# Attention, routing and two expert layers on one core: the expert choice and two weight subtractions in other steps of a group

## The diff under test

In every group but the first:

- `choose` of the group before moves from step 2 to step 1, and waits for one step's logits less. TensorE gets a wait in step 2: its logits go into the bank that `choose` reads, so it waits for the first two operations of `choose`.
- the low part of expert 0 moves from step 1 to step 2.
- the low part of expert 1 moves from step 3 to step 0 of the next group; the last one comes behind the loop, ahead of the last group's `choose`.
- `counts` stays in step 2 and `slots` in step 3.

```diff
+            def first_weights_low(e, c):
+                dve.wait_ge(s_hi, 2 * c + e + 1)
+                cols = bass.ds(WN // CH * c, WN // CH)
+                dve.tensor_tensor(W_low[e][:, cols], W_raw[e][:, cols],
+                                  W_high[e][:, cols], ALU.subtract).then_inc(s_lo, 1)
+
...
-                        if b == 2 and not start:
+                        if b == 1 and not start:
                             choose(c - 1, g + 1)
                         if b == 3 and not start:
                             if first > 0:
                                 dve.wait_ge(s_scat[B - 1], 16 * c - 16)
                             slots(c - 1)
-                        if b % 2 == 1:
-                            e = b // 2
-                            dve.wait_ge(s_hi, 2 * c + e + 1)
-                            cols = bass.ds(WN // CH * c, WN // CH)
-                            dve.tensor_tensor(W_low[e][:, cols], W_raw[e][:, cols],
-                                              W_high[e][:, cols], ALU.subtract).then_inc(s_lo, 1)
+                        if b == 2:
+                            first_weights_low(0, c)
+                        if b == 0 and not start:
+                            first_weights_low(1, c - 1)
                         dve.wait_ge(s_y, g + 1)
                         dve.wait_ge(s_dgv, g + 1)
...
                         own_sums(g + 2)
+            first_weights_low(1, CH - 1)
             dve.wait_ge(s_lo, 2 * CH)
             dve.sem_inc(s_we, 2)
...
                             pe.wait_ge(s_emb_ok, 1)
 
 
+                        if b == 2 and not start:
+
+                            pe.wait_ge(s_ch, 4 * (c - 1) + 2)
                         logits(g)
                         x_transposes(g, (half + (b - 1) // B) % 2, (b - 1) % B)
```

## The program it belongs to

```python
def _attn_ref(r, k, v, w, u):            # 4 batches, 8 heads, 768 tokens, 48 wide
    ...
    for t in range(S):
        kt, vt, rt = (k[:, :, t], v[:, :, t], r[:, :, t])
        cur = np.einsum('bhd,bhe->bhde', u[None] * kt, vt)
        y[:, :, t] = np.einsum('bhd,bhde->bhe', rt, state + cur)
        state = w[None, :, :, None] * state + np.einsum('bhd,bhe->bhde', kt, vt)

def _moe_ref(x, expert_emb, tau, w1, w2):
    ...
    logits = xn @ en.T / tau
    expert_idx = np.argmax(logits, axis=1)
    ...
    for e in range(E):
        mask = expert_idx == e
        h = np.maximum(x[mask] @ w1[e], 0.0)
        out[mask] = gate_w[mask, None] * (h @ w2[e])

def _moe2_ref(x, w_gate, w_val, w_out, rms_g):
    rms = np.sqrt(np.mean(x * x, axis=-1, keepdims=True) + 1e-06)
    xn = x / rms * rms_g
    g = xn @ w_gate
    silu = g * (1.0 / (1.0 + np.exp(-g)))
    return (silu * (xn @ w_val) @ w_out)
```

## The kernel as it stood

| | |
|---|---|
| time, median of 3 runs | 961.85 us (946.92 to 966.79) |
| the profiled execution: time, span | 949.55 us, 947.9 us |
| TensorE (PE) busy over the span | 904.8 us, 95% |
| VectorE (DVE) busy over the span | 477.0 us, 50% |
| VectorE busy from 100 to 150 us, from 150 to 200 us | 44.17 us, 42.99 us |
| GpSimd (POOL) busy in these two | 39.22 us, 38.05 us |
| granted TensorE clock in these two, and from 250 to 400 us | 0.93, 0.89; 1.00 |
| `W_low` in step 1 (at 149.63 us), in step 3 (at 137.91 us) | 2.01 us, 1.21 us |
| `choose`, from 128.83 us to the end of `oh` at 130.77 us | 1.94 us |
| `RT` of the last group's step 3 ends, `slots` starts | 190.8 us |
| VectorE's last sum of the attention ends; `choose` of the last group starts | 195.8 us; 197.56 us |

### Profiler output for the unedited kernel

How to read it: one execution, slowest core, us unless ns; L and a number is a source line. 1 busy time by engine, 2 the same in 40 slices (tenths; PEclk the granted TensorE clock), 3 DMA queues, 4 the chain that set the end, 5 groups by cost and what they waited for, 6 DMA issues and landing times.

```text
span 947.9 us, 15511 instructions
## 1 busy us (share of the span) xinstructions
PE 904.8 (95%) x5282; PEld 811.8 (86%) x5283; DVE 477.0 (50%) x907; ACT 274.8 (29%) x561; POOL 328.9 (35%) x281
## 2 busy tenths in 40 slices
PE   6899999949999999999989999999999999999997
PEld 6898899947888888888868898898898898899886
DVE  7588898873355556554435504614613622631530
ACT  1132332312232323324234224314313413422220
POOL 5378677746757638366700010010000000001001
PEclk9799999978999999999989999999999999999999
DMA  7156444446558629467710100100000100000000
GB/s 286 52 200 221 145 139 163 141 142 227 150 184 285 230 88 327 149 204 259 216 43 1 34 34 0 33 25 8 33 17 17 33 17 17 0 8 25 1 1 34
DMA packets 44430, 99.29 MB, mean 105 GB/s; under 512 B 8040, under 2 KB 26768, under 8 KB 44400
## 3 DMA queue, kind: packets, MB, share of 16 engines
q0 software_dynamic: 19920, 56.07, 17.7%
q1 hardware_dynamic: 20016, 36.75, 12.4%
q10 hardware_dynamic: 4464, 6.10, 2.0%
HBM read 82.55 MB, written 16.34 MB: 104 GB/s over the span
## 4 chain that ended last, share of the span: by engine, by line
issue 42%; PE 40%; DVE 9%; DMA 3%; POOL 3%; ACT 1%; SPq 1%; ACTq 0%; DVEq 0%; POOLq 0%
PE bank L1149 11%; PE bank L1016 6%; PE bank L1017 6%; PE bank L1018 6%; POOL out L545 2%; PE bank L1156 2%; PE bank L1117 2%; DVE RT L719 2%; PE bank L1089 2%; PE bank L1114 1%; DMA y_sorted<-y_out 1%; DVE As L794 1%; PE bank L1108 1%; DMA W_raw<-in_moe_w 1%; PE bank L1131 1%
## 5 line engine op out<-in xcount | busy, mean ns | idle before, releaser
L545 POOL DMA_INDIRECT out<-Ob,tok_u x24 | 23.1, 964 | 446.9 <-ACT Ob L663 446.9
L1016 PE MATMUL bank<-XFH,GU_high 128*128 128x512 f32 x432 | 169.6, 393 | 2.9 <-DVE XFL L961 2.9
L1017 PE MATMUL bank<-XFL,GU_high 128*128 128x512 f32 x432 | 169.4, 392 | 0.0
L1018 PE MATMUL bank<-XFH,GU_low 128*128 128x512 f32 x432 | 169.3, 392 | 0.0
L988 DVE TENSOR_TENSOR tt<-bank,hf 128x512 f32<-128x512 f32 x72 | 49.7, 691 | 145.2 <-ACT hf L649 145.2
L1016 PEld LDWEIGHTS bank<-XFH,GU_high 128*128 128x128 f32 x432 | 81.8, 189 | 20.1 <-DVE XFL L961 3.2
L1016 PE MATMUL bank<-WOH,HTH 128*128 128x384 f32 x288 | 98.2, 341 | 0.0
L1018 PE MATMUL bank<-WOH,HTL 128*128 128x384 f32 x288 | 96.6, 335 | 0.0
L1018 PEld LDWEIGHTS bank<-XFH,GU_low 128*128 128x128 f32 x432 | 81.8, 189 | 17.1
L1017 PE MATMUL bank<-WOL,HTH 128*128 128x384 f32 x288 | 96.4, 335 | 0.0
L1017 PEld LDWEIGHTS bank<-XFL,GU_high 128*128 128x128 f32 x432 | 81.8, 189 | 16.9
(11 more groups left out here) (208 smaller groups left out, 1772.4 us busy)
## 6 DMA issues: line engine op xcount, KB each, us to landing
tok<-in_rkv SPq DMA_DIRECT2D x26, 576.0 KB, 4.0
W_raw<-in_moe_w POOLq DMA_DIRECT2D x12, 768.0 KB, 13.1
W_high<-in_moe_w POOLq DMA_DIRECT2D x12, 768.0 KB, 14.3
Rt<-in_r_t SPq DMA_DIRECT2D x26, 256.0 KB, 4.3
W_raw<-in_moe_w POOLq DMA_DIRECT2D x6, 1024.0 KB, 7.3
W_high<-in_moe_w POOLq DMA_DIRECT2D x6, 1024.0 KB, 9.6
xr<-x_sorted SPq DMA_DIRECT2D x28, 192.0 KB
y_sorted<-y_out ACTq DMA_DIRECT2D x27, 192.0 KB, 2.0
```

The costliest lines, as they stand in the source:

```text
L545: pool.indirect_dma_start(out=out, out_offset=bass.IndirectOffsetOnAxis(ap=tok_u[:, t:t + 1], axis=0), in_=Ob[:, t % 2, :], in_offset=None ...
L1016: pe.matmul(dst, lh, rh, start=first, stop=False)
L1017: pe.matmul(dst, lh, rl, start=False, stop=False)
L1018: return pe.matmul(dst, ll, rh, start=False, stop=last)
```

## A guess before measuring

VectorE and TensorE were taken to bound the attention's steps in turn; 1.05 us gained in each of four groups and some 0.5 us in the last make about 5 us, giving 956 us, range 944 to 965.

## On the chip

Slower: a run takes 1.6% more time than it did.

The changed kernel took 968.6 us (963.05 to 973.29, 4 runs), the kernel before 959.06 us (946.92 to 966.79, 4 runs): a ratio of 1.0155, 95% interval 1.0089 to 1.022. In a second set of runs on one chip the ratio was 1.0118 (1.0003 to 1.0233). So the change made the kernel slower, by some 1 to 1.5%, where 956 us and a small gain had been forecast. Ratios, and the runs called kept further down, leave out every run that lies over 1.5% above the fastest of its kernel in the same set.

The account below looks back on a forecast made before the run.

Parts of the forecast that it names:

- what stands behind step 0: Attention step 0: VectorE's 4.7 us plus `W_low` (1.2 to 2.0) gives 6.4 us, against TensorE's own floor of 6.1.
- The sum: Attention, VectorE's time over four steps: 6.4, 6.65, 7.0 and 6.3 us, together 26.35 against 27.4 us a group.
- The gain in a group: Attention, each group of four steps: 1.05 us less; four groups gain it whole, the last some 0.5 us.
- the dip: TensorE at 1.2 GHz for some us after step 2's stall, making step 3 late by about 1.2 us; probably goes.
- the stall at `choose`: Step 2: `choose` ends late, TensorE waits 0.6 us for it, VectorE 0.7 us for the counts; expected to go.
- The other side: Attention: every `W_low` meets GpSimd's work (2.01 us, not 1.21), clock dips stay or move; 966 us; slower, chance 0.03.

## Looking back

### Why the prediction was wrong

**The main cause.** The changed kernel is slower because TensorE spends some 25 us more at its lower clock level (1.2 GHz): 94 us of the span in the median run, against 69 before. A line through the runs gives 0.375 us of time for each of these, so 9.6 us, from which 1.3 us of gain at equal clock are to be taken: 8.3 us, where the medians of the runs kept for the ratios differ by 7.7 (964.4 and 956.7). In the profiled execution TensorE is at the lower level from 102 to 147 us: four steps of 11.3 to 12.0 us, where steps at the full clock take 6.1 to 7.4. This low stretch follows on a wait of 2.35 us in which TensorE had nothing to do, at the turn from step 0 to step 1 of the third group. It does so in all three profiles that have this wait, and no such stretch stands there in the four profiles in which the wait is 0.4 to 0.7 us. With two spare products on TensorE a step ahead of the wait, and nothing else changed, the wait was 0.70 us, the low stretch was gone and the kernel took 950.6 us instead of 964.4 (ratio to the kernel before 0.9911, 0.9856 to 0.9967). With expert 1's low part put back in step 3 the wait was 0.44 us, the low stretch was gone as well, and the kernel took 951.9 us (0.9923, 0.9851 to 0.9994). Up to the third group its profile and the changed kernel's have the same low stretch and lie within 1 us of each other; at the end of the attention the changed kernel is 19.8 us behind. Not all of the 23 us between the profiled executions of the kernel before and the changed one come from the change: 8.4 of them were there before the third group, from a low stretch in the first group that the kernel before has too, for 13 us in one profile and 60 in another.

**The step that failed is what stands behind step 0.** The sum took VectorE alone there, 4.7 us and a `W_low` of 1.2 to 2.0, and put a wait of TensorE for GpSimd at nothing. But at the turn to step 1 TensorE needs `Kh`, and GpSimd has two scatters of step 3 to do ahead of it. In the kernel before, expert 1's low part stood on VectorE behind `slots` and held TensorE back while GpSimd scattered. With it gone from there, TensorE comes 1.1 us sooner against the scatters in the third group, and GpSimd ends `Kh` 0.8 us later, as `dgv` takes 1.55 us instead of 0.84 beside the moved `W_low`: the wait grows from 0.43 to 2.35 us. In the later groups it is 1.2 us, where there was none. Which of the two halves matters more to the clock was not tried apart: the spare products undo mainly the first, the part put back undoes both. I had read the GpSimd operations as contention that lengthens VectorE's work, and never followed GpSimd's own chain to what TensorE transposes next. The Trainium skill, page "GPSIMD Engine Reference", section "1. Specifications", states that GpSimd's SBUF interfaces are shared with VectorE, with contention from VectorE instructions with two SBUF inputs; `W_low` is one of these, and the 1.98 us of `Kh` beside it, against 0.99 alone, agree.

**The gain in a group came near by misses that cancel.** I forecast 26.35 us a group against 27.4, and it took 26.54. Step 0 took 7.4 us (forecast 6.4), since `W_low` took 2.02 us and `RT` 2.48, where `RT` takes 1.63 without `W_low` in the step; step 1 took 6.5 (6.65), step 2 6.5 (7.0), step 3 6.1 (6.3). The 27.4 hold a dip of the clock; a group of the kernel before at the full clock takes 27.2. And the moved part of expert 1 has no share in the gain: with it back in step 3 a group took 26.03 us, and moved alone it made a group of the kernel before 0.5 us longer (27.7).

**The clock was misread.** I saw the dip behind the stall at `choose`, expected it to go, and it went. But I took it to make step 3 late by 1.2 us, when it cost under 0.2: with no dip at all the kernel before still took 7.23 us for that step, against 7.41, as `slots` and `W_low` fill VectorE. And I took the clock as something that only the stall at `choose` could bring down, but for dips of 0.6 us a group. A wait elsewhere was followed by 45 us at the lower level, over ten times as long as a dip. The Trainium skill, page "TensorE: Matmul & The Clock Gate", section "HAM oscillation — how this bites in real kernels", has a kernel whose waits between groups of products bring its clock down again and again, and puts the loss at half of the time at the lower level. By that formula 25 us would cost an estimated 12.5 us; the runs here give 0.375 instead of 0.5 (0.42 with every run counted), so 9.6, and the measurement decides.

**The other side came near in number by luck.** The way to be slower was given as every `W_low` meeting GpSimd's work with the dips staying or moving to other steps, 0.6 us in each of five groups and 1.2 us at the end, 966 us; measured were 968.6. But no small loss in every group made that number: the groups at the full clock gained, and one low stretch lost it all. I gave the range up to 965 us because the time before spread over 20 us. That spread was itself a sign: run again, the kernel before went from 946.7 us at a clock of 0.974 to 984.7 us at 0.932, so its time hung on the clock more than on any term of my sum.

**What stays open.** How long a low stretch lasts. In the kernel before with only expert 1's low part moved, the same 2.35 us of waiting was followed by 13 us at the lower level, not 45, and its median was 954.5 us, level with the kernel before (ratio 1.001, 0.9968 to 1.0052). So the moved low part explains that the clock falls there, not that it stays down. Whether the rest of the change keeps it down is not shown: there is one profile of that kernel, from another chip, on which the changed kernel was not run. The first group has a low stretch of its own in all of the kernels, from 13 to 60 us, with no wait that this change touches ahead of it; what sets its length was not found either.

### What to carry to other kernels

Before moving work from one step to another on one engine, follow the chain of the other engines in both steps. In the step that receives it, the work fitted into VectorE's idle 1.44 us by the sum, but met GpSimd's operations. In the step that gave it away, it had held TensorE back while GpSimd caught up, and without it TensorE came early and stood idle. Where the granted clock of the runs differs, compare the time at equal clock and the time at the lower level apart; here a gain of 1 to 3 us at equal clock was hidden under 10 us of clock. And look where an added instruction runs, not only whether the time improves: the spare products ran a step ahead of the wait that they were meant to fill, and helped by making TensorE later, at 0.1 us a group.

### What the runs showed of the hardware

- TensorE can be busy all of the time and still stay at 1.2 GHz: in the changed kernel, from 103 to 146 us, it idled for nothing that the profile shows, at a granted clock of 0.50, over four steps of small products (64 to 128 rows, 8 to 128 columns). In the first group of the kernel before it did so for 13 us in one profile and 60 us in another; behind its dips at `choose` it came back within 4 us.
- The length of the wait does not settle it alone: after waits of 0.6 us the clock dipped in one profile of the kernel before and not in another, and after waits of 1.2 us it stayed up in the changed kernel.
- Time at the lower level is not equally dear: a dip of 3.4 us behind `choose` cost under 0.2 us of a step that VectorE bounds (7.41 against 7.23 us), while the line through all kernels gives 0.375 us for each microsecond.
- `dgv` on GpSimd took 1.55 us instead of 0.83 beside VectorE's subtraction of two SBUF tensors, and `Kh` 1.98 instead of 0.99.
